# Twenty extra matmuls at the start, and a last projection that hands over sum by sum

**Profile.** The page is one execution under the profiler, slowest core; times in us unless marked ns, Lnnn a source line. Parts: engine busy times, 40 slices in busy tenths (PEclk is TensorE's granted clock), DMA queues, the critical chain, the costliest instruction groups (busy, mean ns, idle before and its releaser), DMA issues.

```text
span 1008.4 us, 14276 instructions
## 1 busy us (share of the span) xinstructions
PE 986.8 (98%) x4885; PEld 817.0 (81%) x4885; DVE 537.5 (53%) x766; ACT 527.6 (52%) x895; POOL 132.1 (13%) x150
## 2 busy tenths in 40 slices
PE   5999999999999999999999999999999999999997
PEld 4989898888878888878888888888888888888886
DVE  7999996767767777678777322222222222222221
ACT  4676677878888878888877222212211122211112
POOL 2232336000000000035555400000000000000000
PEclk9999999999999999999999999999999999999999
DMA  6666641000000000011111100000100000000001
GB/s 205 200 213 197 206 131 49 15 1 1 1 1 0 0 0 0 0 31 47 48 47 48 39 1 1 1 1 21 43 0 0 0 0 31 32 0 1 1 1 63
DMA packets 36492, 42.27 MB, mean 42 GB/s; under 512 B 2912, under 2 KB 24928, under 8 KB 36448
## 3 DMA queue, kind: packets, MB, share of 16 engines
q1 hardware_dynamic: 36448, 41.69, 13.4%
HBM read 36.96 MB, written 4.72 MB: 41 GB/s over the span
## 4 chain that ended last, share of the span: by engine, by line
PE 87%; DVE 6%; issue 4%; ACT 2%; DMA 1%; DVEq 0%; ACTq 0%
PE banks L904 28%; PE banks L906 28%; PE banks L905 27%; DVE suffix L698 2%; DVE prefix L715 2%; PE banks L930 2%; PE banks L945 1%; DVE probs L732 1%; PE banks L950 1%; ACT qt L508 0%; DVE state L746 0%; PE banks L935 0%; DMA out_dram<-rows_out 0%; PE banks L960 0%; PE banks L970 0%
## 5 line engine op out<-in xcount | busy, mean ns | idle before, releaser
L904 PE MATMUL banks<-xhi,whi 128*128 (+1 forms) x720 | 284.6, 395 | 0.0
L906 PE MATMUL banks<-xhi,wlo 128*128 (+1 forms) x720 | 283.1, 393 | 0.0
L905 PE MATMUL banks<-xlo,whi 128*128 (+1 forms) x720 | 280.5, 390 | 0.0
L863 DVE TENSOR_TENSOR prod<-prod,banks 128x512 f32<-128x512 f32 x72 | 49.5, 688 | 288.8 <-PE banks L906 288.8
L904 PE MATMUL banks<-ghi,whi 128*128 128x512 f32 x504 | 199.4, 396 | 1.6 <-DVE xraw L847 1.3
L906 PE MATMUL banks<-ghi,wlo 128*128 128x512 f32 x504 | 197.7, 392 | 0.0
L905 PE MATMUL banks<-glo,whi 128*128 128x512 f32 x504 | 196.3, 389 | 0.0
L906 PEld LDWEIGHTS banks<-xhi,wlo 128*128 128x128 f32 x720 | 135.1, 188 | 32.3
L905 PEld LDWEIGHTS banks<-xlo,whi 128*128 128x128 f32 x720 | 135.2, 188 | 30.9
L904 PEld LDWEIGHTS banks<-xhi,whi 128*128 128x128 f32 x720 | 135.1, 188 | 28.6
L596 ACT ACTIVATE prod<-banks 128x512 f32<-128x512 f32 x72 | 43.1, 598 | 185.6 <-PE banks L906 184.8
(11 more groups left out here) (74 smaller groups left out, 961.8 us busy)
## 6 DMA issues: line engine op xcount, KB each, us to landing
xb<-f_dram SPq DMA_DIRECT2D x24, 256.0 KB, 3.1
kb<-k_dram SPq DMA_DIRECT2D x24, 256.0 KB, 3.3
qb<-q_dram SPq DMA_DIRECT2D x24, 256.0 KB, 3.6
raw<-w_out_dram SPq DMA_DIRECT2D x28, 192.0 KB, 2.3
vb<-v_dram SPq DMA_DIRECT2D x24, 192.0 KB, 2.4
out_dram<-rows_out SPq DMA_DIRECT2D x15, 256.0 KB, 2.2
raw<-w_in_dram SPq DMA_DIRECT2D x16, 192.0 KB, 2.5
raw<-w_gate_dram SPq DMA_DIRECT2D x12, 192.0 KB, 2.5
```

What stands on the lines that cost most here:

```text
L863: dve.tensor_tensor(prod[:, i % NPROD], prod[:, i % NPROD], h_ps[1][:, :], ALU.mult).then_inc(p_done, 1)
L904: pe.matmul(ps, hi, xh, start=first, stop=False)
L905: pe.matmul(ps, hi, xl, start=False, stop=False)
L906: return pe.matmul(ps, lo, xh, start=False, stop=last)
```

**Old kernel.**

| what | value |
|---|---|
| time, median of 3 runs | 1010.26 us (1009.83 to 1011.07) |
| profiled execution: its own time, its span | 1010.55 us, 1008.4 us |
| TensorE busy | 986.8 us, 98% of the span |
| VectorE busy, ScalarE busy | 537.5 us, 527.6 us |
| memsets of VectorE end | 3.07 us |
| first matmul starts | 9.68 us |
| TensorE idle between the first and the second chunk's scores | 2.46 us |
| last matmul ends | 1003.05 us |
| last copy out of PSUM ends | 1005.67 us |
| DMA data of the last stores: first burst, then without a long pause | 1002.0 to 1002.9, 1003.8 to 1007.4 us |

**Computes.**

```python
def _attn_ref(q, k, v, f_logit):              # B, H, S, D = 4, 8, 768, 48
    f = 1.0 / (1.0 + np.exp(-f_logit))
    for t in range(S):
        state = f[:, :, t, :, None] * state + np.einsum('bhd,bhe->bhde', k[:, :, t], v[:, :, t])
        y[:, :, t] = np.einsum('bhd,bhde->bhe', q[:, :, t], state)
    return y
def _moe_ref(x, w_in, w_out):                 # 3072 x 384, d_ff 2048
    h = x @ w_in
    sp = np.where(h > 20.0, h, np.log1p(np.exp(np.minimum(h, 20.0))))
    return (h * np.tanh(sp)) @ w_out
def _moe2_ref(x, w_gate, w_val, w_out):       # d_ff 1536
    gate = 1.0 / (1.0 + np.exp(-(x @ w_gate)))
    return (gate * (x @ w_val)) @ w_out
def reference(...):                           # the three, one after the other
    x = _attn_ref(q, k, v, f_logit).transpose(0, 2, 1, 3).reshape(3072, 384)
    return _moe2_ref(_moe_ref(x, w_in, w_out), w_gate, w_val, w_out2)
```

**Modification.** TensorE runs 16 matmuls of ident by causal into bank 6 before anything else, and 4 more ahead of the second chunk's scores (after the first chunk's). Nothing reads their result. In the last unit of the last pass every projected sum signals by itself. VectorE copies c = 0 and c = 1, ScalarE c = 2, all three into columns of xraw that are dead by then, so that no copy waits for a store. SyncE stores c = 0 and c = 1, ScalarE issues the store of c = 2.

```diff
+WARM = 16
+        def last_rows(c):
+            return out[c * P:(c + 1) * P, N_TOK - TILE:N_TOK]
...
-            for t in range(TP):
-                store(NPASS - 1, t)
+            store(NPASS - 1, 0)
+            for c in range(KC - 1):
+                sp.wait_ge(last_done, c + 1)
+                sp.dma_start(last_rows(c), xraw[:, c, 0:TILE]).then_inc(last_stored, 16)
...
+            def last_sums():
+                act.wait_ge(last_sum_done, KC)
+                act.activation(xraw[:, 2, 0:TILE], acc[TP * KC - 1][:, :], ACT.Copy).then_inc(act_last_done, 1)
+                act.wait_ge(act_last_done, 1)
+                act.dma_start(last_rows(2), xraw[:, 2, 0:TILE]).then_inc(last_stored, 16)
...
-            dve.wait_ge(acc2_done, NPASS * N2)
-            dve.wait_ge(stored[SLOT[TP - 1][1]], ((NPASS - 1) * len(uses) + uses.index((TP - 1, 1))) * 16 + 16)
-            dve.tensor_copy(rows[TP - 1][1], acc[(TP - 1) * KC + 1][:, :]).then_inc(last_done, 1)
+            for c in range(KC - 1):
+                dve.wait_ge(last_sum_done, c + 1)
+                dve.tensor_copy(xraw[:, c, 0:TILE], acc[(TP - 1) * KC + c][:, :]).then_inc(last_done, 1)
...
+            def warm(count):
+                for _ in range(count):
+                    pe.matmul(bank[6][:, 0:P], ident[:, :], causal[:, :], start=True, stop=True)
...
+                if isinstance(b, int) and (b, n) == (0, 0):
+                    warm(WARM)
+                if isinstance(b, int) and (b, n) == (0, 2):
+                    warm(WARM // 4)
                 for lag, do in ((1, scores), (3, features), (2, values)):
...
-                mm.then_inc(acc2_done, 1)
+                    if isinstance(p, int) and (p, i) == (NPASS - 1, N2 - 1):
+                        mm.then_inc(last_sum_done, 1)
+                if not isinstance(p, int) or (p, i) != (NPASS - 1, N2 - 1):
+                    mm.then_inc(acc2_done, 1)
```

More of the change, by code:

```diff
@@ L220, in attention_mlp_mlp @@
         phi_done, p_ready, acc2_done, o_done, stored = sem("phi_done"), sem("p_ready"), sem("acc2_done"), sem("o_done"), [sem(f"stored{i}") for i in range(KC + 1)]
-        last_done = sem("last_done")
+        last_sum_done, act_last_done, last_done, last_stored = sem("last_sum_done"), sem("act_last_done"), sem("last_done"), sem("last_stored")
         N1 = J1 * TP
@@ L350, in store @@
                 for c in range(KC):
[L352 to L355, removed]
+                    sp.wait_ge(o_done, (p * TP + t) * KC + c + 1)
                     sp.dma_start(out[c * P:(c + 1) * P, bass.ds(p * PASS + t * TILE, TILE)],
@@ L361, in _ @@
                     store(p, t)
-            for t in range(TP):
-                store(NPASS - 1, t)
+            store(NPASS - 1, 0)
+            for c in range(KC - 1):
+                sp.wait_ge(last_done, c + 1)
+                sp.dma_start(last_rows(c), xraw[:, c, 0:TILE]).then_inc(last_stored, 16)
             for slot in range(KC + 1):
-                sp.wait_ge(stored[slot], 16 * NPASS * len(USES[slot]) + 16)
+                sp.wait_ge(stored[slot], 16 * (NPASS * len(USES[slot]) - sum(t == TP - 1 for t, c in USES[slot])) + 16)
+            sp.wait_ge(last_stored, 16 * KC)
         @block.gpsimd
@@ L625, in sums_out @@
                 for c in range(KC):
-                    if isinstance(p, int) and (p, t, c) == (NPASS - 1, TP - 1, 1):
-                        continue
                     uses = USES[SLOT[t][c]]
@@ L630, in sums_out @@
                     act.activation(rows[t][c], acc[t * KC + c][:, :], ACT.Copy).then_inc(o_done, 1)
+            def last_sums():
[3 more added lines that the diff above has]
+                act.dma_start(last_rows(2), xraw[:, 2, 0:TILE]).then_inc(last_stored, 16)
             def glu(p, i):
                 if (at := back(p, i, 2, N2, NPASS)) and at[1] >= N2 - TP:
-                    sums_out(*at)
+                    if isinstance(at[0], int) and at == (NPASS - 1, N2 - 1):
+                        last_sums()
+                    else:
+                        sums_out(*at)
                 if isinstance(p, int) and (p, i) == (0, 0):
@@ L889, in _ @@
             run(dve, NPASS, N2, PEELED, 0, glu, 1)
-            uses = USES[SLOT[TP - 1][1]]
-            dve.wait_ge(acc2_done, NPASS * N2)
-            dve.wait_ge(stored[SLOT[TP - 1][1]], ((NPASS - 1) * len(uses) + uses.index((TP - 1, 1))) * 16 + 16)
-            dve.tensor_copy(rows[TP - 1][1], acc[(TP - 1) * KC + 1][:, :]).then_inc(last_done, 1)
+            for c in range(KC - 1):
+                dve.wait_ge(last_sum_done, c + 1)
+                dve.tensor_copy(xraw[:, c, 0:TILE], acc[(TP - 1) * KC + c][:, :]).then_inc(last_done, 1)
         @block.tensor
```

**After the run.** Run time stayed within half a per cent, down by 0.42%.

The changed kernel takes 1006.15 us (median of 6 runs, 1005.93 to 1006.70), against 1010.13 us (1009.83 to 1011.07) for the kernel before in the same comparison: a ratio of 0.9958, 95% interval 0.9949 to 0.9968. That is 4.0 us less; the prediction had 1007.6 us. The profiled execution took 1006.70 us, with a span of 1004.5 us against 1008.4 us.

The account below looks back on a forecast made before the run. The prediction took the chunks' loop through TensorE, ScalarE and VectorE to set the start's pace and full DMA engines to limit the end. It summed 1010.26 - 2.2 (start) - 0.5 (end) = 1007.6 us, range 1006.0 to 1009.2 us.

Parts of the forecast that it names:

- the extra matmuls speed up the scores and that the chain hands this on: Start of the span: slow first and second scores shorten, the chunks' loop through TensorE, ScalarE and VectorE passes on about 2.2 us.
- the bound of 3.4 us: Start, at best: 1.76 + 0.69 us of scores and about 0.9 us of transposes and values, 3.4 us in all.
- should end near 7 us: Start: the 16 matmuls fit into the 9.68 us ahead of the first scores but end near 7 us.
- the first term: Start: the first scores' possible saving of 1.76 us, counted by half because the clock may fall again.
- What I feared: Start: after the 16 matmuls end near 7 us, the clock may fall again during the first scores.
- the 2.2 us of the forecast: Start of the span: the gain counted in the sum, about 2.2 us.
- VectorE then goes on earlier by as much, so the gain stays: After the first chunks: VectorE goes on earlier by what the start wins, so about 2.2 us stays.
- one store's long issue made the stores late: End: one first-tile issue took 1.625 us; if it stays, only 0.3 us is won, if it goes up to 1.2 us.
- the new end gives 0.5 us: End: the last two copies' wait goes away; between 0.3 us and up to 1.2 us possible, 0.5 us counted.
- the limit: End: the DMA engines are full, at 0.95 to 1.03, from 1003.8 to 1007.4 us with five stores of 256 KB.

**Why the prediction was right in its direction and too small in its size.**

**The main cause.** The kernel became faster because TensorE is busy with matmuls nobody reads until its first real work arrives, and so has its full clock for it. With those 20 matmuls alone added and the old end kept, the kernel took 1006.43 us, ratio 0.9953; with the new end alone it took 1010.37 us, ratio 0.9991 with 1 inside the interval. The full change took 1006.15 us, ratio 0.9958. In the traces the first scores fell from 3.75 to 1.97 us and the second from 2.68 to 1.97 us, and the first MLP begins 2.7 us earlier.

The granted clock shows 0.50 (1.2 GHz) from 17.8 to 21.3 us before the change and 1.00 (2.4 GHz) there after it. For the very first scores it shows 1.00 in both, although they took twice as long before, so it is the duration and not the record that tells the clock there. The Trainium skill, "TensorE: Matmul & The Clock Gate", Part 1, states that the throttled state is the default and that activity releases it; the traces agree, with 3.75 against 1.97 us. The same page, under "Seeing it yourself", warns that the clock's trace events can be unreliable; the 1.00 beside 3.75 us looks like such a case.

**That the extra matmuls speed up the scores and that the chain hands this on: right.** At the fourth chunk's scores the gain was 3.41 us, which meets the bound of 3.4 us that the prediction had added up, by some luck: the first scores start 0.27 us later than before (9.95 against 9.68 us), the two scores give 1.78 and 0.71 us, and transposes and values gave 1.2 us where 0.9 had been counted.

**That the 16 matmuls "should end near 7 us", so that only half of the first term, the first scores' 1.76 us, comes: the step that failed.** Each of these matmuls is two instructions, so the 16 took 6.76 us and ended at 9.98 us, as the first scores came up; at the slow rate one instruction takes 0.21 us. The first term had to be counted whole, 1.78 instead of 0.88 us. What I feared can happen, only not here: with 8 instead of 16 ahead of the first scores (and 8 instead of 4 ahead of the second) they ended at 6.63 us, 3.03 us of idle time followed, the first scores took 3.59 us, and the kernel took 1007.84 us. Whether TensorE had there come to its full rate and lost it again, or had never reached it with so little work, is not shown. The sum had a slip as well: 0.88, 0.69 and 0.9 us make 2.5 us and not the 2.2 us of the forecast.

**"VectorE then goes on earlier by as much, so the gain stays": wrong in part.** Of the 3.41 us won by the fourth chunk, 2.66 us were left at the first MLP; the traces of the other kernels with extra matmuls gave back 0.5 to 1.0 us in the same stretch. VectorE is busy for 0.96 of the time from 13 to 47 us, and at 43 us TensorE stood idle for 0.91 us for work that had passed through VectorE (its weight loads waited 1.03 us, against 0.23 us before); that VectorE is the cause is read from this, not tested. The prediction's 2.2 us for the start were thus too few by about 0.5 us against the change's own trace (2.66 us), and by 0.9 us against the trace with the start alone (3.1 us).

**That one store's long issue made the stores late, and that the new end gives 0.5 us: the number fits, the reason does not.** The 1.625 us issue was not the kernel's: a second trace of the unchanged kernel has none above 0.43 us, and the six traces of changed kernels have none above 0.51 us. The tail from the last matmul to the end of the span is 4.47 to 4.55 us in the three traces with the old end and without that issue (the unchanged kernel again, and two with extra matmuls alone), and 4.07 to 4.14 us in those with the new end. That is 0.4 to 0.5 us for the new end; the rest of the 1.3 us between the first two traces, 0.8 us, is what the one long issue cost that one execution. The prediction had the limit right: the DMA engines are full, with a share of 1.02 to 1.04 from 1000 to 1003 us in the changed kernel. (It read 0.95 to 1.03 for all of 1003.8 to 1007.4 us before; from 1005 to 1006 us the share was 0.88.) The last issue now comes 0.7 us after the last matmul (1001.09 against 1000.43 us), where it was 1.5 us in the second trace of the unchanged kernel, and yet the end comes only 0.4 us sooner: the 1.57 MB of the six stores take 4.1 us from their first byte to their last, and only a pause of about 0.4 us between them, which the traces with the old end show, could be closed. In the median times even these 0.4 us are not clear of the scatter.

**What of the 4.0 us is left open.** Start and end by the traces make 2.7 to 3.1 plus 0.4 to 0.5, 3.1 to 3.6 us, against 4.0 us between the medians, and the start alone makes 3.1 us by its trace against 4.2 us between medians (1006.43 against 1010.68 us beside it). The kernel before scatters: 1008.98 to 1014.47 us in those 26 runs, where the kernel with the start alone kept to 1006.24 to 1006.71 us in 7. Both traces of the kernel before have a mean granted clock of 0.998. Twelve of the 26 runs have it too, with a median of 1009.8 us, and against these the start alone gains 3.4 us, near its trace; the other 14, with a mean granted clock from 0.995 to 1.000, have a median of 1012.1 us. So much of what the medians show beyond the traces lies in executions of the kernel before that were mostly slower than the traced ones. The grouping was made after the times were known, there is no trace of a run from the second group, and what slows them stays open.

**What to carry to other kernels.**

Where TensorE waits for its first inputs, let unread matmuls run up to the moment at which the real work can begin: a gap of 1.16 us ahead of the first scores did no harm here, while half the matmuls and a gap of 3.03 us left those scores slow. Size them by the duration of a measured instruction of the same form at the slow rate, and count how many instructions one call becomes. At the end of a kernel, ask first whether the DMA engines are full from the first store to the last: if they are, earlier hand-overs of the late stores are worth only the pauses they close. And before a rare long item of one trace is put into a sum, look at the same kernel a second time.

**What the runs showed that was not expected.**

- The same 16 matmuls took 6.76 us (changed kernel), 6.17 us (with the old end) and 5.21 us (without the four ahead of the second scores), all from 3.22 us on. The moment at which TensorE came to its full rate thus moved by some us between executions, and the two shorter ones left 0.29 and 1.16 us idle ahead of the first scores without harm.
- 2.46 us of idle time between the first and the second scores were followed by a granted clock of 0.50 in the kernel before (17.8 to 21.3 us), where TensorE had been busy for 4.6 us ahead of it, and by none in the trace of the kernel with the sixteen matmuls ahead of the first scores and none ahead of the second, where it had been busy for most of the 8.8 us from 3.2 to 12.0 us. Idle time alone does not tell whether the clock falls.
- In the first trace of the kernel before, the long issue (1.625 us) of a store started at 1001.68 us, and a fetch of 16 KB of code began between 1001.5 and 1001.7 us. This is the DMA view of the kernel before from 1001.0 to 1001.8 us (queue and kind; packets, MB, share of the engines):

```profile
q8 instruction: 1, 0.02, 9.7%
```

  In the seven other traces no such fetch fell into the stores, and no issue was long. That is one coincidence in one trace, not a cause shown; no run put a fetch there on purpose. The Trainium skill, "Runtime: NRT & Kernel Launch", "Instruction fetch mechanics", states that code is refilled in blocks of 16 KiB by the sequencer's own DMA queue and that crossing a block is mostly hidden; the 16 KB of this packet agree, and the seven traces without a long issue do not speak against the second part.
